# Expert down projection of the second token half: six 512-column tiles become seven 384-column products, summed in device memory by adding DMAs

## The diff under test

- Half 1 gets the seven-product down projection for every slice but the first (f = 0 uses a plain product of eight 384-column tiles for both halves). Every later unit carries 14 parts.
- Of each such unit's 14 parts ScalarE (in three units VectorE) copies the first eight into x_all and VectorE adds the other six to it. GpSimd then starts two DMAs, one for each half of the model width, that add x_all to out_t in device memory. For half 0 this goes on to its last unit; for half 1 the sum is loaded back before the last two units, and these are added on chip and stored.
- In every up projection M2 accumulates in the bank of M1; ScalarE copies M1 to the bank of M6 between them, and VectorE's addition c11 is gone.
- GpSimd splits seven blocks of a down weight instead of eight, with its work in another order around the DMAs.

```diff
-PRODUCTS = (("M1", 0, "A11", "B11", True), ("M5", 1, "S1", "T1", True), ("M6", 0, "S2", "T2", False),
-            ("M2", 2, "A12", "B21", True), ("M7", 0, "S3", "T3", False), ("M4", 0, "A22", "T4", False),
+PRODUCTS = (("M1", 2, "A11", "B11", True), ("M5", 1, "S1", "T1", True), ("M6", 0, "S2", "T2", False),
+            ("M2", 2, "A12", "B21", False), ("M7", 0, "S3", "T3", False), ("M4", 0, "A22", "T4", False),
             ("M3", 1, "S4", "B22", False))
...
-PLAIN, HEAVY = (1, 2, 2, 2, 2, 2, 0), (2, 2, 0, 1, 2, 0, 2)
+STEADY = (2, 2, 2, 2, 2, 2, 2)
...
+def by_vector(q):
+    return q in (Q1 + 3, NQ - 3, NQ - 1)
...
 def heavy(q):
-    return UNITS2[q - Q1][1] == 0 and q != Q1
+    return UNITS2[q - Q1][0] > 0
 def down_tiles(q):
-    return T1N if q == Q1 else PARTS if heavy(q) else T2N
+    return PARTS if heavy(q) else T1N
...
+            def add_parts(q, half):                      # GpSimd
+                f, j = UNITS2[q - Q1]
+                if f == 1 + j:
+                    pool.wait_ge(stored[j], 16)
+                else:
+                    pool.wait_ge(added[j][half], 16 * (f - 1 - j))
+                c = slice(2 * half, 2 * half + 2)
+                if f < F2 - 1:
+                    pool.wait_ge(posted, down_first(q) + (14 if half else 10))
+                    nc.gpsimd.dma_start(out_t[j][:, c, :, :], x_all[j][:, c, :, :], accum_op=ALU.add,
+                                        max_dma_last_dim=6 * KB).then_inc(added[j][half], 16)
+                    return
...
+            for f in range(4, F2):
+                q = Q_OF[(F1 + f - 2, 0)]
+                split_wd_lo(D1 + f - 1, 0, 3)
+                add_parts(q, 0)
+                add_parts(q, 1)
+                split_wd_lo(D1 + f - 1, 3)
+                split_w(F1 + f)
+                add_parts(q + 1, 0)
+                add_parts(q + 1, 1)
+                split_wd_hi(D1 + f)
...
-            def tile2(q, i, n, half=0, halves=1):
...
-                for v in range(2):
-                    mm = three(bank[6 + (n + half) % 2][:, o], h2_hi[:, v, t // SPB, c], ...)
...
+            def begin_u2(q):                             # ScalarE, in place of copy_up(q, "M1", m1)
...
+                nc.scalar.activation(bank[3 * s][:, 0:TB], bank[3 * s + 2][:, 0:TB], ACT.Copy).then_inc(u_copied, 1)
-            def c11(q):                                  # VectorE
-                nc.vector.tensor_tensor(bank[3 * s + 2][:, 0:TB], bank[3 * s + 2][:, 0:TB], m1[:, slot(q), :], ALU.add)
...
+            def post_part(q, first, last):               # ScalarE
...
+                    if f == 1 + j and i == 0:
+                        act.wait_ge(stored[j], 16)
+                    elif f > 1 + j and i in (0, 2):
+                        act.wait_ge(added[j][half], 16 * (f - 1 - j))
+                    nc.scalar.activation(x_all[j][:, 2 * half + s, a, :], bank[6 + s][:, 0:TB], ACT.Copy).then_inc(posted, 1)
...
             # VectorE, after the last unit's up projection
-            post2(n, 2)
-            lo12(NQ - 1)
-            post2(n + 2, last - n - 2)
-            for half in range(2):
-                post_tile(NQ - 1, T2N - 1, last, half, 2)
+            q = NQ - 1
+            hidden_sum4(q, "S4")
+            post2(q - 1, 10, 12)
+            hidden_lo4(q, 0)
+            hidden_lo4(q, 1)
+            post2(q - 1, 12, 14)
+            a22_lo(q)
+            hidden_lo4(q, 2)
+            hidden_lo4(q, 3)
+            post2(q, 0, 14)
```

More of the change, by code:

```diff
@@ L127, with sum_count, part_round, inner_count @@
 JOBS2 = [(q, i) for q in range(Q1, NQ) for i in range(down_tiles(q))]
-def part_round(f):
-    return RP + f - 1
+def sum_count(q, name):
+    order = ("S3", "S2", "S1", "S4") if q == Q1 + 3 else ("S1", "S3", "S2", "S4")
+    return 4 * part_round(q) + order.index(name) + 1
+def part_round(q):
+    return RP + sum(heavy(i) for i in range(Q1, q))
+def inner_count(q):
+    return 4 * (q - Q1)
 def tiles_before(d):
@@ L152, in wd_count @@
         return NP * DP + d - DP + 1
-    return NP * DP + 2 + (NP + 1) * (d - D1 - 1) + place + 1
+    return NP * DP + 2 + NP * (d - D1 - 1) + place + 1
 def wd_sum_count(d):
@@ L306, in build @@
         p_stored = sem("p_stored")
-        p_in = [sem(f"p_in{a}") for a in range(2)]
+        p_in = [[sem(f"p_in{j}{a}") for a in range(2)] for j in range(J)]
         hid_sums = sem("hid_sums")
@@ L313, in build @@
         posted = sem("posted")
-        stored = sem("stored")
+        stored = [sem(f"stored{j}") for j in range(J)]
+        loaded = [sem(f"loaded{half}") for half in range(2)]
+        added = [[sem(f"added{j}{half}") for half in range(2)] for j in range(J)]
         block = ctx.enter_context(nc.Block())
@@ L395, in load_p @@
                         sp.wait_ge(p_stored, 16)
[L396 to L400, removed]
+                        if j == 0:
+                            sp.wait_ge(hid_ready, 2 * (Q1 - 1 + a))
+                        else:
+                            sp.wait_ge(down_done, first_part(RP + 1))
@@ new lines, in load_p, with store, load_result @@
+                    n = SPJ * j + SPB * a
+                    rows = p_rows[e, n:n + SPB, :].rearrange("n t -> (n t)")
+                    sp.dma_start(p_row[j][a][:, :], rows.unsqueeze(0).to_broadcast([P, TB])).then_inc(p_in[j][a], 16)
+            def store(q):
+                j = UNITS2[q - Q1][1]
+                sp.wait_ge(posted, down_first(q + 1))
+                sp.dma_start(out_t[j], x_all[j][:, :, :, :]).then_inc(stored[j], 16)
+            def load_result(half):
+                sp.wait_ge(added[1][half], 16 * (F2 - 4))
+                c = slice(2 * half, 2 * half + 2)
+                sp.dma_start(x_all[1][:, c, :, :], out_t[1][:, c, :, :]).then_inc(loaded[half], 16)
@@ new lines, in store_last @@
+            def store_last():
+                for half in range(2):
+                    for a, parts in QUADRANTS[half]:
+                        c = slice(2 * half, 2 * half + 2)
+                        if parts == PARTS:
+                            for d in (2, 3):
+                                sp.wait_ge(posted, down_first(NQ - 1) + parts - 3 + d)
+                                sp.dma_start(out_t[1][:, d, a, :], x_all[1][:, d, a, :]).then_inc(stored[1], 16)
+                        else:
+                            sp.wait_ge(posted, down_first(NQ - 1) + parts)
+                            sp.dma_start(out_t[1][:, c, a, :], x_all[1][:, c, a, :]).then_inc(stored[1], 16)
@@ L425, in _ @@
             load_w(F1 + 1)
-            load_p(0)
+            load_p(0, 0)
+            load_p(0, 1)
             load_wd(D1 + 1)
-            for f in range(2, F2):
-                load_w(F1 + f)
+            load_w(F1 + 2)
+            store(Q1)
+            load_w(F1 + 3)
+            load_wd(D1 + 2)
+            for f in range(3, F2):
                 load_wd(D1 + f)
+                if f < F2 - 1:
+                    load_w(F1 + f + 1)
+                if f == 3:
+                    store(Q1 + 3)
                 if f % NE == 0:
[L432 to L445, removed]
+                    load_p(f // NE, 0)
+                    load_p(f // NE, 1)
+            load_result(0)
+            load_result(1)
+            store_last()
+            sp.wait_ge(stored[0], 16)
+            sp.wait_ge(stored[1], 16 * 6)
+            for half in range(2):
+                sp.wait_ge(added[0][half], 16 * F2)
+                sp.wait_ge(added[1][half], 16 * (F2 - 4))
         @block.gpsimd
@@ L502, in split_w_lo @@
                 pool.wait_ge(w_hi_ready, c + 1)
-                for _, _, _, ws, _ in PRODUCTS[first:last]:
+                for place in range(first, last):
+                    ws = PRODUCTS[place][3]
+                    if c > F1 + 3 and place:
+                        pool.wait_ge(w_ready, NP * c + place)
                     nc.gpsimd.tensor_tensor(w_lo[c % 2][:, WS[ws], :, :], w_block(c, ws),
@@ L525, in sum_wd, with split_wd_hi, split_wd, split_wd_lo @@
                 wd_op(d, "T4", "B21", "T2")
-            def split_wd(d):
+            def split_wd_hi(d):
                 sum_wd(d)
                 pool.wait_ge(wd_sums, wd_sum_count(d) + 4)
-                hi, raw = (wd_hi[d % 2], wd_raw[d % 2][:, 0:NP, :]) if d < DP else (wd4_hi[d % 2], wd4_raw[d % 2][:, :, :])
+                hi, raw = (wd_hi[d % 2], wd_raw[d % 2][:, 0:NP, :]) if d < DP else (wd4_hi[d % 2][:, 0:NP, :], wd4_raw[d % 2][:, 0:NP, :])
                 nc.gpsimd.tensor_scalar(hi[:, :, :], raw, 1.0, 1.0, ALU.mult, ALU.mult).then_inc(wd_hi_ready, 1)
+            def split_wd(d):
+                split_wd_hi(d)
                 split_wd_lo(d)
-            def split_wd_lo(d):
+            def split_wd_lo(d, first=0, last=NP):
                 i = d % 2
                 pool.wait_ge(wd_hi_ready, d + 1)
-                for _, _, ws, _, _ in DOWNS:
+                for place in range(first, last):
+                    ws = DOWNS[place][2]
```

(164 more changed lines are left out.)

458 lines of the change are left out of this document (169 added, 289 removed).

## What the kernel has to compute

```python
# attention: decayed linear recurrence, B=2, H=8, S=768, head 64
state = gamma * state + outer(k_t, v_t);  y_t = scale * q_t @ state
x = y as (1536 tokens, 512)
# MoE 1: RMS norm, then gated layer, FF 1536
xn = x / rms(x) * rms_g
x = (silu(xn @ w_gate) * (xn @ w_val)) @ w_out
# MoE 2: 4 experts, FF 1024 each, all of them applied
p = probs / (probs.sum(-1) + 1e-9)
out = sum over e of p[:, e] * (relu(x @ w1[e]) @ w2[e])
```

## Baseline

| what | value |
|---|---|
| median of 3 runs | 821.58 us (821.48 to 822.13) |
| the profiled execution's own time | 820.89 us |
| its span in the profile | 819.1 us |
| PE busy, share | 807.5 us, 99% |
| DVE busy, share | 662.9 us, 81% |
| ACT busy, share | 277.7 us, 34% |
| POOL busy, share | 579.7 us, 71% |
| granted TensorE clock, all slices | 0.9 or more |
| DMA, mean over the span | 55 GB/s; 349 GB/s in the first fortieth |

### Its profile

The page is one execution under the profiler, slowest core; times in us unless marked ns, Lnnn a source line. Parts: engine busy times, 40 slices in busy tenths (PEclk is TensorE's granted clock), DMA queues, the critical chain, the costliest instruction groups (busy, mean ns, idle before and its releaser), DMA issues.

```text
span 819.1 us, 14051 instructions
## 1 busy us (share of the span) xinstructions
PE 807.5 (99%) x4888; PEld 769.1 (94%) x4888; DVE 662.9 (81%) x1104; ACT 277.7 (34%) x509; POOL 579.7 (71%) x646
## 2 busy tenths in 40 slices
PE   8999999999999999999999999999999999999998
PEld 8889999999999998998899999999999999999997
DVE  4799968888888869985877877977977887887876
ACT  3586643333333334641222222222222322322321
POOL 3899996959687848982998568568559559559500
PEclk9999999999999999999999999999999999999999
DMA  9812002100010101101002101101100111110004
GB/s 349 326 41 78 27 26 27 53 26 27 26 52 26 50 29 46 52 2 52 26 27 70 52 1 52 52 6 67 52 15 38 52 33 39 52 50 4 27 1 154
DMA packets 17347, 44.81 MB, mean 55 GB/s; under 512 B 4608, under 2 KB 7040, under 8 KB 17280
## 3 DMA queue, kind: packets, MB, share of 16 engines
q1 hardware_dynamic: 16992, 43.27, 15.1%
q10 hardware_dynamic: 288, 0.65, 0.2%
HBM read 40.76 MB, written 3.16 MB: 54 GB/s over the span
## 4 chain that ended last, share of the span: by engine, by line
PE 90%; DVE 5%; issue 2%; DMA 2%; SPq 1%; ACT 0%; DVEq 0%
PE bank L720 30%; PE bank L722 29%; PE bank L721 29%; DMA ring<-qkv 2%; DVE probs L1280 1%; PE bank L699 1%; DVE out_acc L1506 0%; DVE h_raw L1474 0%; DVE x_all L1300 0%; PE bank L649 0%; PE bank L669 0%; DVE wd_raw L1384 0%; DVE x_lo L352 0%; DVE x_sum L348 0%; DVE h_raw L1372 0%
## 5 line engine op out<-in xcount | busy, mean ns | idle before, releaser
L720 PE MATMUL bank<-x_hi,w_hi 128*128 128x384 f32 x784 | 263.5, 336 | 1.4 <-issue 0.7
L722 PE MATMUL bank<-x_lo,w_hi 128*128 128x384 f32 x784 | 262.5, 335 | 0.0
L721 PE MATMUL bank<-x_hi,w_lo 128*128 128x384 f32 x784 | 262.4, 335 | 0.0
L504 POOL TENSOR_TENSOR w_lo<-w_raw,w_hi 128x256 fp32r<-128x256 f32 x196 | 159.2, 848 | 4.7 <-ACT w_hi L914 2.6
L720 PEld LDWEIGHTS bank<-x_hi,w_hi 128*128 128x128 f32 x784 | 147.2, 188 | 6.4 <-issue 3.6
L721 PEld LDWEIGHTS bank<-x_hi,w_lo 128*128 128x128 f32 x784 | 147.2, 188 | 2.9
L722 PEld LDWEIGHTS bank<-x_lo,w_hi 128*128 128x128 f32 x784 | 147.2, 188 | 0.0
L515 POOL TENSOR_TENSOR wd_raw<-wd_raw 128x256 f32<-128x256 f32 x76 | 60.5, 817 | 119.7 <-DMA wd_raw<-wd 118.2
L720 PE MATMUL bank<-h_hi,wd_hi 128*128 128x384 f32 x398 | 134.3, 337 | 4.1 <-issue 1.7
L722 PE MATMUL bank<-h_lo,wd_hi 128*128 128x384 f32 x398 | 133.3, 335 | 0.0
L721 PE MATMUL bank<-h_hi,wd_lo 128*128 128x384 f32 x398 | 133.2, 335 | 0.0
(11 more groups left out here) (105 smaller groups left out, 1180.9 us busy)
## 6 DMA issues: line engine op xcount, KB each, us to landing
w_raw<-wu SPq DMA_DIRECT2D x28, 512.0 KB, 4.3
ring<-qkv SPq DMA_DIRECT2D x23, 512.0 KB, 9.2
wd_raw<-wd SPq DMA_DIRECT2D x22, 512.0 KB, 3.5
p_row<-p_rows SPq DMA_DIRECT2D x8, 192.0 KB, 4.8
out_t<-x_all SPq DMA_DIRECT2D x4, 384.0 KB, 2.4
out<-out_acc SPq DMA_DIRECT2D x5, 256.0 KB, 2.0
ring<-qkv ACTq DMA_DIRECT2D x1, 512.0 KB, 7.5
y_first<-t_y_decay SPq DMA_DIRECT2D x1, 256.0 KB, 8.2
```

Of the source, the lines that this page charges most:

```text
L504: nc.gpsimd.tensor_tensor(w_lo[c % 2][:, WS[ws], :, :], w_block(c, ws), w_hi[c % 2][:, WS[ws], :, :].bitcast(F32), ALU.subtract).then_inc( ...
L720: pe.matmul(dst, s_hi, m_hi, start=first, stop=False, skip_group_check=True)
L721: pe.matmul(dst, s_lo, m_hi, start=False, stop=False, skip_group_check=True)
L722: return pe.matmul(dst, s_hi, m_lo, start=False, stop=last, skip_group_check=True)
```

## On the chip

New time over old: 1.0026, so close to no change.

The changed kernel takes 824.01 us (median of 7 runs, 821.87 to 825.59) against 821.8 us before (7 runs): a ratio of 1.0026, 95% interval 1.0016 to 1.0036. It is slower by a quarter of a per cent, where 810.5 us was forecast. Its fastest run had a mean granted TensorE clock of 0.998 and its slowest one of 0.992, while it was 0.999 or 1.0 in all 20 runs of the kernel before that were taken with the experiments. The profiled execution has a span of 821.6 us against 819.1.

The account below looks back on a forecast made before the run. TensorE was taken to bound the last stage, busy 99% of the span. From 821.6 us, 16.0 of columns came off and 4.5 of longer tail went on, ending at 810; predicted 810.5 us, between 805 and 817.

Parts of the forecast that it names:

- 1 us for stalls: Allowance for stalls at the adding DMAs and at the change of stages: 1 us.
- The columns: Last stage, TensorE: 36 matmuls of 512 columns become 42 of 384 in each of 15 units, saving 16.0 us.
- The tail: Kernel end after the last up product: 13.2 us before, an estimated 18 after, losing 4 to 5 us of the saving.
- work moved there: In the tail, 18 parts are left, 9.4 us instead of 8.4: 1 us of the 5 us longer tail.
- The steady stage: Last stage's units: VectorE has some 22 operations, about 12.4 us of 14.6, ScalarE under 9; both fit.
- The adding DMAs: Last stage: 1.5 MB a unit, 108 GB/s, fits if adding costs less than half the plain store's 160 GB/s.
- The strongest way named to a slower kernel: Late adding DMAs or GpSimd weights idle TensorE 1 us in each of 28 units: 838 us; slower overall 0.10.

## Afterwards

### Why the prediction was wrong

The forecast was 810.5 us: 16.0 us of columns saved, 4 to 5 us lost in a longer tail, 1 us for stalls. The kernel took 824.01 us. (The forecast's sum, 821.6 - 16.0 + 4.5 = 810.1, leaves out the 1 us that it allows for stalls; with it the sum is 811.1. That is small beside the miss.)

- **The columns: right.** 512-column matmuls start 0.232 us apart and 384-column ones 0.1735 us, before and after. The last stage has 16.4 us less of them.
- **The tail: right in kind, too small.** From the last up product's last matmul to the end the traces show 14.7 us before and 21.0 after, 6.3 us more where 5 were forecast. A part is three matmuls of the down projection into one of two PSUM banks. VectorE adds 14 parts there one behind the other; each part's matmuls write the bank that the addition two parts earlier reads, so two parts take 1.50 us (0.57 addition, 0.14 until the matmul starts, 0.78 matmuls) and not 1.04. Part of it is also the order of VectorE's program: with the additions of four parts moved between the remainders the tail gave back 1.2 us. The tail before was misread: the last up product's last matmul starts at 804.4 us and not near 805.9, TensorE loses 0.4 us twice behind it and not 1.6 once, and its last matmul starts at 816.15, later than the 814.6 at which its tiles were said to end. Of the longer tail 1 us was taken for work moved there, but the columns behind the last up product are the same, 10.4 us (54 matmuls before, 60 of 384 columns, or 20 parts and not 18, after), so all of the 6.3 us is loss, where 4 to 5 were counted.
- **The steady stage, where VectorE was to have about 12.4 us of work in 14.6 a unit, which fits, with 1 us for stalls: this step failed.** Over its columns the inside of the stage has 11.6 us more than before (5.0 in the first seven units, 1.7 in the steady ones, 4.9 in the last unit but one). It failed twice. First, the operations were priced at one duration, some 0.56 us, whatever ran beside them. Half 1's remainders now have both inputs in SBUF, GpSimd has lost the idle stretches in which half 0's ran before, and beside GpSimd's work they take 1.30 us for 768 columns and 0.95 to 1.38 us for 384; with GpSimd's remainder work cut to an eighth of its columns they take 0.96 and 0.56 to 0.58. VectorE was 97% busy from 440 to 760 us, not 85%; with GpSimd's work cut it was 82%. Second, the sum was of a common unit, while in three units VectorE adds eight more parts, 4.4 us at 0.55 each, more than the 2.2 us that were thought free; and these additions stand behind five remainder operations.
- **The adding DMAs: right that they fit.** With each one's 768 KB cut to 32 KB the kernel took 822.56 us, 1.5 us less between medians whose runs overlap.
- **The strongest way named to a slower kernel** was TensorE idle for weights or transfers, 838 us. It was not behind the loss: over the last stage TensorE waited 9.6 us for VectorE's additions to x_all, 0.4 us for GpSimd's weights and for no transfer.

```profile
PE bank L809 <- DVE x_all L1593: 9.6, 12, 2.3
PE bank L809 <- issue: 2.9, 2, 1.7
PE bank L809 <- ACT x_all L1112: 0.5, 1, 0.5
PE bank L809 <- POOL wd_lo L602: 0.4, 1, 0.4
```

(What is waited for: us in total, times, longest us.)

The main cause of the measured outcome: at two places inside the last stage TensorE waits for VectorE's additions of partial products. These are two of the three units whose first eight parts VectorE adds in ScalarE's place. With ScalarE copying them in those units too (the earlier sum left out) the kernel took 813.37 us, 10.6 us less. Moving only the first two additions of such a unit ahead of three remainder operations, with nothing left out, gave 817.52 us, 6.5 us less, and with four of the last unit's moved too 816.3 us, which is faster than before (ratio 0.9936, 0.992 to 0.9953). The waits need VectorE's slowness beside GpSimd as well: with GpSimd's remainders cut the kernel took 814.78 us, with both edits 810.29, and 13.7 us less together is well under the 19.8 of the two alone. At those two places one wait of 2.5 and one of 2.15 us were followed by the lower clock, for 1.6 us more each. The third of these units is the last one, and how much its additions cost the tail stays open: with ScalarE's copies one of three waits there went, but the clock fell in that trace, and the tail was 20.6 us, from 21.0. What remains at 810.29 us is mainly the longer tail, 19.5 us against 14.7, which the forecast had.

On the contention, the Trainium skill, SBUF — State Buffer, section Who interferes with whom, states that a VectorE instruction with two inputs in SBUF contends with a GpSimd instruction that reads SBUF, and that one with at most one such input, outside the 2-port perf modes, does not. The traces agree: with two inputs a 768-column remainder took 1301 ns in the mean beside GpSimd's full work, 961 beside the cut one, and 948 before, where no GpSimd operation overlapped it; with one input in PSUM, 384 columns took 551 ns in the kernel before and, for the addition to x_all, 551 after.

### What to carry to other kernels

When TensorE is full and a change takes work from it, sum the other engines' work for the costliest unit, not the common one, and price each operation by rows where its neighbour engine is busy and its inputs lie in the same memories. An operation that is fast in the old kernel may be so only because it runs where the neighbour is idle. An operation that frees a PSUM bank belongs in the program right behind the first moment when it can run; here one moved statement, acting in two units, was worth 6.5 us. The end of a kernel has no other work to hide a loop of two banks, so its tail is summed apart, by the latency of the loop.

### What the runs showed of the hardware

- After single waits of 2.5 and 2.15 us TensorE's clock went from its upper level (2.4 GHz, granted 1.00) to its lower one (1.2 GHz), and the distance of 384-column matmuls from 0.17 to 0.32 us for ten of them, though the granted clock had been 1.00 for over 380 us before each. Where moving the additions cut the waits to about 1.0 and 0.35 us, the granted clock in these slices stayed 1.00, and a single wait of 1.6 us inside the stage was not followed by a lower clock either.
- The same waits are not always followed by the same clock. Behind the last up product every trace of the changed kernel and its variants has waits of 0.4, 1.4 and 1.1 us within 5 us, and the changed kernel has a fourth of 1.6 us soon after. In four traces the clock fell at the end of the third wait or around the next one: with the additions moved in the two units alone, with GpSimd's remainders cut, with the transfers cut, and with ScalarE's copies. In the other three it stayed up past the last matmul's start: in the changed kernel, with the last unit's additions moved too, and with ScalarE's copies and GpSimd's cut together. Over the seven runs of the changed kernel the mean granted clock lay between 0.991 and 0.998.
- GpSimd's own operations were longer too: its remainder of a down weight took 779 ns before and 977 after (128 x 256, 500 to 780 us). That the overlap with VectorE's operations is the reason was not tested for these.
- An adding DMA of 768 KB landed in 9.2 us at the median, a plain load of as much from the same tensor in 5.5 us; starting one takes 0.95 us of GpSimd (500 to 780 us). With 32 KB instead of 768 one landed in 2.9 us, and starting it took as long (0.94 us).
